# Attention and two MLPs in one kernel: queries and keys stored twice in DRAM and loaded by one transfer of 128 rows per head

## The edit

The host stores q and k of each head twice, one copy behind the other, so that the DRAM array has 128 rows per head in place of 64. SyncE loads them by one transfer for all 128 partitions. The semaphore of the buffer then rises by 16 per head and not by 32, and GpSimd's wait counts so. The bytes that reach SBUF are the same, and nothing else is touched.

```diff
 def attention_and_mlp(nc, qkT, v, s, w_in, w_out, g_ln, w1, w2, w3, w_out2, out):
     HEADS, D, _, S = qkT.shape
+    D //= 2
...
             def load_qk(h, par):
 
                 rows = qkT[bass.ds(h, 1)].rearrange("a d i s -> (a d) (i s)")
-                for copy in range(2):
-                    dst = qk_raw[par][D * copy:D * (copy + 1), :, :].rearrange("p i s -> p (i s)")
-                    sp.dma_start(dst, rows).then_inc(qk_loaded[par], 16)
+                sp.dma_start(qk_raw[par][:, :, :].rearrange("p i s -> p (i s)"), rows).then_inc(qk_loaded[par], 16)
...
             def qk_high(t, par, known):
 
-                pool.wait_ge(qk_loaded[par], (t - par) * 16 + 32)
+                pool.wait_ge(qk_loaded[par], (t - par) * 8 + 16)
...
     laid["qk"] = _np.stack([inputs[n].reshape(B * H, S, D).transpose(0, 2, 1) for n in ("q", "k")], axis=2)
+    laid["qk"] = _np.concatenate([laid["qk"], laid["qk"]], axis=1)
```

## The computation

```python
def _attn_ref(q, k, v, s):                 # q, k, v: (4, 8, 576, 64), s: (4, 8, 576)
    B, H, S, D = q.shape
    scores = (1.0 / np.sqrt(D)) * np.matmul(q, k.transpose(0, 1, 3, 2))
    causal = np.triu(np.ones((S, S), dtype=bool), k=1)
    cum = np.cumsum(np.maximum(s, 0.0), axis=-1)
    bias = -(cum[:, :, :, None] - cum[:, :, None, :])
    scores = np.where(causal, -1000000000.0, scores + np.minimum(bias, 0.0))
    scores = scores - np.max(scores, axis=-1, keepdims=True)
    attn = np.exp(scores)
    attn = attn / (np.sum(attn, axis=-1, keepdims=True) + 1e-09)
    return np.matmul(attn, v)

def _moe_ref(x, w_in, w_out, g_ln):        # w_in 512x1024, w_out 1024x512
    h = x @ w_in
    e = np.exp(h - np.max(h, axis=-1, keepdims=True))
    solu = h * (e / (np.sum(e, axis=-1, keepdims=True) + 1e-09))
    mu, var = ...                          # mean and variance of solu over its last axis
    return ((solu - mu) / np.sqrt(var + 1e-06) * g_ln) @ w_out

def _moe2_ref(x, w1, w2, w3, w_out):       # w1, w2, w3 512x768, w_out 768x512
    return np.maximum(np.maximum(x @ w1, x @ w2), x @ w3) @ w_out

attn_out = _attn_ref(**attn_kwargs)
x = attn_out.transpose(0, 2, 1, 3).reshape(2304, 512)
return _moe2_ref(_moe_ref(x, ...), ...)
```

## Baseline

| What | Before |
|---|---|
| Device time, median of 3 (lowest to highest) | 746.23 us (745.2 to 746.96) |
| Profiled execution: its own time, and its span | 745.12 us, 743.3 us |
| TensorE matmul busy | 709.4 us (95%) |
| VectorE, ScalarE, GpSimd busy | 393.9, 320.5, 253.9 us |
| Granted TensorE clock, mean | 0.997 |
| DMA packets, bytes | 58230, 59.47 MB |
| Share of the chain that ended last: TensorE, VectorE, DMA, SyncE's queue | 71%, 8%, 5%, 4% |
| Issue of `qk_raw` loads: count, size, issue to landing | 64, 288 KB each, 4.4 us |

### One profiled run, no edit

The page is one execution under the profiler, slowest core; times in us unless marked ns, Lnnn a source line. Parts: engine busy times, 40 slices in busy tenths (PEclk is TensorE's granted clock), DMA queues, the critical chain, the costliest instruction groups (busy, mean ns, idle before and its releaser), DMA issues.

```text
span 743.3 us, 12597 instructions
## 1 busy us (share of the span) xinstructions
PE 709.4 (95%) x4248; PEld 659.3 (89%) x4248; DVE 393.9 (53%) x700; ACT 320.5 (43%) x765; POOL 253.9 (34%) x284
## 2 busy tenths in 40 slices
PE   3899999998899979999999999999999999999998
PEld 3788898887887878989898999989999999899996
DVE  6999999999868655463535446403213123032120
ACT  3888898898865334242424334212122121121211
POOL 8767678888798443524111000000000000000000
PEclk9999999999999999999999999999999999999999
DMA  8698988889664052810000031010010000100101
GB/s 182 156 210 216 193 190 190 192 189 216 147 155 98 1 130 42 206 50 1 1 1 0 1 114 57 1 43 0 1 43 1 16 27 1 42 0 0 42 0 42
DMA packets 58230, 59.47 MB, mean 80 GB/s; under 512 B 23572, under 2 KB 45204, under 8 KB 58164
## 3 DMA queue, kind: packets, MB, share of 16 engines
q1 hardware_dynamic: 58196, 59.02, 33.4%
HBM read 44.15 MB, written 10.10 MB: 73 GB/s over the span
## 4 chain that ended last, share of the span: by engine, by line
PE 71%; DVE 8%; DMA 5%; issue 5%; ACT 4%; SPq 4%; POOL 2%; DVEq 0%; ACTq 0%; POOLq 0%
PE ps L675 10%; PE ps L674 10%; PE ps L673 10%; PE ps L593 4%; PE ps L592 4%; PE ps L591 4%; PE ps L518 3%; PE ps L520 3%; PE ps L519 3%; PE ps L689 3%; PE ps L690 3%; PE ps L688 3%; DMA qk_raw<-in_qk_dram 3%; PE ps L484 3%; DVE nmax L1085 2%
## 5 line engine op out<-in xcount | busy, mean ns | idle before, releaser
L675 PE MATMUL ps<-x_lo,w_hi 128*128 (+1 forms) x432 | 144.4, 334 | 0.0
L673 PE MATMUL ps<-x_hi,w_hi 128*128 128x384 f32 x432 | 144.3, 334 | 0.0
L674 PE MATMUL ps<-x_hi,w_lo 128*128 128x384 f32 x432 | 144.3, 334 | 0.0
L873 ACT ACTIVATE probs<-ps,nmax 128x576 f32<-128x576 f32 (+4 forms) x160 | 82.7, 536 | 6.7 <-DVE nmax L1085 6.7
L484 PE MATMUL ps<-ident,probs 128*128 128x128 f32 x480 | 75.7, 282 | 9.9 <-DVE pt_lo L1092 7.2
L1092 DVE TENSOR_TENSOR pt_lo<-ps,pt_hi 128x512 fp32r<-128x512 f32 (+1 forms) x128 | 78.2, 652 | 6.8 <-ACT pt_hi L883 3.1
L674 PEld LDWEIGHTS ps<-x_hi,w_lo 128*128 128x128 f32 x432 | 81.1, 188 | 0.2
L673 PEld LDWEIGHTS ps<-x_hi,w_hi 128*128 128x128 f32 x432 | 81.1, 188 | 0.2
L675 PEld LDWEIGHTS ps<-x_lo,w_hi 128*128 128x128 f32 x432 | 81.1, 188 | 0.0
L466 PE MATMUL ps<-k_a,q_a 128*128 128x288 f32 (+2 forms) x192 | 63.1, 336 | 14.4 <-DMA qk_b<-setup 10.8
L883 ACT ACTIVATE pt_hi<-ps 128x512 fp32r<-128x512 f32 (+1 forms) x128 | 69.7, 573 | 12.8 <-PE ps L484 10.6
(11 more groups left out here) (100 smaller groups left out, 1424.8 us busy)
## 6 DMA issues: line engine op xcount, KB each, us to landing
qk_raw<-in_qk_dram SPq DMA_DIRECT2D x64, 288.0 KB, 4.4
xT<-halves SPq DMA_DIRECT2D x32, 144.0 KB, 2.4
xb_dram<-halves SPq DMA_DIRECT2D x32, 144.0 KB, 2.5
xb<-xb_dram SPq DMA_DIRECT2D x24, 192.0 KB, 3.6
rinvB<-rsum_dram SPq DMA_DIRECT2D x24, 192.0 KB, 4.5
stage<-in_moe_w_dram SPq DMA_DIRECT2D x18, 256.0 KB, 4.6
out_dram<-stage SPq DMA_DIRECT2D x18, 256.0 KB, 2.0
v_raw<-in_v_dram SPq DMA_DIRECT2D x32, 128.0 KB, 4.0
```

The source lines that it names most:

```text
L673: pe.matmul(dst, w_hi[f][:, i, c, :], x2_hi[par][:, c, :], start=(c == 0), stop=False)
L674: pe.matmul(dst, w_lo[f][:, i, c, :], x2_hi[par][:, c, :], start=False, stop=False)
L675: mm = pe.matmul(dst, w_hi[f][:, i, c, :], x2_lo[:, c, bass.ds(g * GT, GT)], start=False, stop=(c == KC - 1))
L873: act.activation(dst, SCORES[c], ACT.Exp, bias=nmax[par][:, c:c + 1], accum_out=sums_all[:, c, bass.ds(t, 1)]).then_inc(exp_done, 1)
```

## Forecast, written ahead of the run

Compute (TensorE and VectorE) was taken to bound attention's steady state, with slack in the loads nearly everywhere. The sum was 746.2 - 0.5 (start) - 0.7 (steady state) = 745.0 us, range 742.5 to 748.0.

## Timing with the edit

About level: a run takes 0.41% less time than it did.

| What | Before | After |
|---|---|---|
| Device time, median (lowest to highest) | 746.23 us (744.72 to 747.95) | 743.67 us (741.23 to 744.8) |
| Ratio after to before, 95% interval | | 0.9959 [0.9948, 0.997] |
| Span of the profiled execution | 743.3 us | 739.4 us |
| TensorE matmul busy | 709.4 us | 708.7 us |
| DMA packets, bytes | 58230, 59.47 MB | 57718, 59.47 MB |

The kernel is faster by 0.41% by the ratio, about 3.1 us; the two medians differ by 2.6 us. The two profiled executions differ by 3.9 us of span. TensorE does the same work in both, and 3.2 of the 3.9 us are its idle time (743.3 - 709.4 against 739.4 - 708.7 us); the other 0.7 us are busy time, which the change does not explain.

A forecast was written before the change was run, and what follows sets the result against it.

The forecast's parts named there:

- I expect one transfer of 128 rows to land about when the second of the pair did: Attention loads: each head still brings 576 KB and DMA engines were 0.88 busy at 198 GB/s, so landing time stays.
- the change removes 17.5 us of SyncE's queue time, nearly all off the path: Attention, SyncE's queue: 32 of 64 issues of about 0.55 us go, nearly all off the path, since SyncE also waits.
- two issues fewer give 0.5 us at the start: Kernel start, TensorE's 10.8 us wait for bias rows: two issues fewer are 1.1 us sooner, counted as 0.5 us.
- the steady state gives 0.7 us: Steady attention: half of TensorE's 1.2 us bias-row waits and a small part of GpSimd's 7.4 us on loads, together 0.7 us.
- a single transfer lands later because two no longer run side by side: Attention loads: landing 1 us or more later on 4.4, GpSimd's waits growing, about 748.5 us; chance of slower 0.18.
- the same: Whole kernel: the outcome of unchanged time, given chance 0.46, beside 0.36 for faster and 0.18 for slower.

## Looking back

### Why the prediction had the direction and the range right, and the size too small

**The main cause.** The change made the kernel 0.41% faster (743.67 us against 746.23, ratio 0.9959 [0.9948, 0.997]) because the transfer that loads a head's queries and keys now covers 128 partitions, where two covered 64 each. The same 190 GB/s of the attention stage then keep the 16 DMA engines 0.70 busy in place of 0.84. From the same doubled DRAM array, two transfers of 64 partitions per head gave 1.0007 [0.9989, 1.0025] of the time before, and two transfers of 128 partitions, with the same bytes and as many issues, 0.9913 [0.9886, 0.9939]. So neither the number of transfers nor the second copy in DRAM made the difference. That the DMA engines' time reaches the kernel's time through loads that land sooner is argued below from the waits, and not shown wait by wait.

**"I expect one transfer of 128 rows to land about when the second of the pair did": this is the step that failed.** It took the DMA engines' time as given by the bytes. Counted from the first issue of a head's load to its last landing, the median of 32 heads fell from 5.3 us to 4.5. With two transfers of 64 partitions from the doubled array it was 5.3, and with two of 128 it was 3.9. The rate at the start shows the same. In the kernel before, from 3 to 4 and from 8 to 9 us (DMA share and GB/s are the last two columns; packets that overlap on an engine can bring the share over 1):

```profile
3.00:4.00 1.00, 0.00 (x0) 0.00 (x0) 0.97 (x3) 0.00 (x0) 0.75 (x4) 1.00 1.00 295
...
8.00:9.00 1.00, 0.00 (x0) 0.00 (x0) 0.93 (x5) 0.00 (x0) 1.00 (x2) 1.00 1.09 175
```

and in the changed kernel:

```profile
3.00:4.00 1.00, 0.00 (x0) 0.00 (x0) 0.96 (x3) 0.00 (x0) 0.75 (x4) 1.00 0.97 369
...
8.00:9.00 1.00, 0.00 (x0) 0.00 (x0) 0.93 (x5) 0.00 (x0) 1.00 (x2) 1.00 0.11 19
```

In the first of these stretches the engines are full in both kernels, and nearly all their packets are the rows of 4608 bytes; 369 GB/s are moved and not 295, and by 8 us the changed kernel is done with what the other still works on at 175 GB/s. A packet of one row took 227 ns on the mean and not 291; the fastest tenth took 178 ns in both, and so did the median packet after, against 301 ns before. So with two transfers of 64 partitions packets waited; a packet that did not wait cost the same. The Trainium skill, in "SBUF — State Buffer", section "Door 1: The DMA port swizzle", says that partitions 0 to 63 reach only 8 of the 16 ports of SBUF's DMA side. Its section "Can I just issue two DMAs to hit both halves?" says of two DMAs, one at partition 0 and one at partition 64, that "they serialize". The direction agrees with the 0.84 and 0.70 here; the ports themselves show in no run. The same page of the Trainium skill, in "Summary: rules for kernel authors", advises for a DMA-bound transfer "Use 128 partitions; one DMA, not several". Here only its first half was needed: two transfers of 128 partitions were as good as one (0.9925 of the time before, against 0.9945 on the same chip).

**The step that the change removes 17.5 us of SyncE's queue time, nearly all off the path: right that it is off the path, and shown.** It removed more, about 32 x (2 x 546 - 360) ns = 23 us, as the issue itself became shorter. With two unused transfers of 8 bytes per row added behind each load, the queue time between load and next issue (1.73 us) exceeded that before (1.42 us), and the ratio was 0.9928 [0.991, 0.9946], against 0.9945 without them on the same chip. SyncE had room: of the first 205 us it waited 23.7 for results to store in the kernel before, 43.7 in the changed kernel, and 12.9 with the additions. The room has an end: with four such transfers per head that wait was 3.1 us, and the kernel took 1.0234 of the time before.

**The step that two issues fewer give 0.5 us at the start, where TensorE waited for bias rows behind the first loads: wrong, it gave nothing.** The loads were done sooner, but TensorE still waited 10.8 us. The chain of waits of the changed kernel, from 0 to 14 us, shows why (start, duration, what):

```profile
1.18 3.63 DMA qk_raw<-in_qk_dram
...
5.16 1.56 POOL mask L728 x3
...
6.80 0.65 POOL q_a L739
7.44 0.64 POOL k_a L740
...
9.19 1.40 POOL qk_b L745
```

The first head's load had landed at 4.8 us, but GpSimd was making the mask until 6.7 us, and its four operations for the head ended at 10.6. In the kernel before, the first load landed at 6.5 us, still before GpSimd had made the mask, and GpSimd's four operations ended at 10.6 too. The last of the bias rows landed at 10.7 us there and at 9.5 us in the changed kernel (computed from the semaphore's records). So they did come 1.2 us sooner, and a second wait of almost the same length hid it: the wait named only the one that ended last.

**The step that the steady state gives 0.7 us, since TensorE and VectorE bound it and loads have slack nearly everywhere: the term was too small.** TensorE's busy time from 12 to 205 us rose from 180.3 to 182.9 us, so 2.6 us of idle time went, over three times the term. Its waits for bias rows fell from 1.2 to 0.5 us and for VectorE's low parts from 7.2 to 6.4. The other 1.1 us are about the size of one wait of 1.4 us for the exponentials, before the score matmuls, which this profile of the changed kernel does not have (the line is of the kernel before):

```profile
PE ps L466 <- ACT probs L873: 1.4, 1, 1.4
```

Such waits vary between executions: this one was 0.9 us in a second profile of the changed kernel. The forecast counted waits that named a load. A stage in which four engines take turns closely may also lose time in waits that name a compute engine, which was late since its input had been. That is the reading that fits; which wait stems from which load was not followed singly, and single waits scatter by as much: that for the bias rows was 1.2 us in the kernel before and 4.7 us with two transfers of 64 partitions from the doubled array, which took the same time.

**The rival, that a single transfer lands later because two no longer run side by side:** it did not happen. The 576 KB landed 4.5 us after their issue, and the two halves before 5.3 us after the first of their two issues (4.4 us each after its own).

So 745.0 us was close to 743.67 us, and the range from 742.5 to 748.0 held it. The size was off: the sum gave 1.2 us, "within 0.2% of before", and the kernel gained about 3.1 us, 0.41%. If "the same", with the largest chance (0.46), meant that 0.2%, the likeliest case did not come. Two errors pulled against each other, 0.5 us at the start that did not exist and a steady gain counted at a quarter. That the range held was partly luck: when both kernels were run again on another chip the ratio was 0.9945, which of 746.23 us would be 742.1 us, just outside. At its other end the range stopped at 748.0 us, short of the 748.5 us that the prediction itself gave for its rival.

### What to carry to other kernels

Count for each DMA how many partitions it covers, not only its bytes and the number of issues: where data go to both halves of the partitions, let each transfer span all 128 and split it along the free dimension if it must be split. A high DMA busy share with a middling rate (here 0.84 at 190 GB/s, against 0.70 at the same rate) was here the sign that packets waited. Before issues are saved on a queue, look at what that queue waits for: while SyncE waited for results to store, the issues were free here. Where one wait is long, look at what else ends just before it, as that is what remains when the named cause is mended.

### What the runs showed of the hardware

- An issue on SyncE's queue took 546 ns for 64 rows of 4608 bytes (519 ns from the doubled array), 360 ns for 128 such rows, 342 ns for 128 rows of 2304 bytes and 353 ns for 128 rows of 8 bytes. Twice the rows took less time to issue (medians); what makes the issue for 64 rows longer stays open.
- Packets of other transfers gained too: those of 256 bytes took 27.2 ns on the mean before and 18.0 after, though the values' transfers were left as they were.
- The cost of added issues came all at once: two unused transfers more per head cost nothing (0.9928 of the time before, beside 0.9945 for the changed kernel), four cost 2.9% over the changed kernel (1.0234 / 0.9945). With four the granted clock was also lower, 0.984 to 0.991 in the five runs.
